# Attention's softmax reciprocals spread over the partitions: two 64-column products against one 128-column transpose

**Trace summary.** One profiled execution on the slowest core, in us unless ns is written; L12 is line 12 of the kernel. 1 busy time (PEld: TensorE's weight loads), 2 busy tenths in 40 slices (PEclk: granted clock), 3 DMA queues, 4 the chain that ended last, 5 costly groups with the idle time before them and its releaser, 6 DMA issues.

```text
span 1291.8 us, 24219 instructions
## 1 busy us (share of the span) xinstructions
PE 1206.7 (93%) x8548; PEld 1076.2 (83%) x8548; DVE 903.2 (70%) x1995; ACT 708.3 (55%) x1469; POOL 640.6 (50%) x610
## 2 busy tenths in 40 slices
PE   4565699999999999999999999999979999998998
PEld 3555699999799899889999979989867888887886
DVE  5999999989898898888898998700543543335400
ACT  4767776666677666677666666622113333333332
POOL 3666654444445445454444444422115677676833
PEclk8877899999999999999999999999979999998999
DMA  4322211411231221131141022034155045454100
GB/s 124 84 74 54 73 28 45 110 32 25 73 93 28 72 72 38 40 97 44 24 121 37 16 68 73 14 90 156 50 175 174 25 171 177 173 175 157 37 13 12
DMA packets 151283, 101.46 MB, mean 79 GB/s; under 512 B 81597, under 2 KB 130749, under 8 KB 151168
## 3 DMA queue, kind: packets, MB, share of 16 engines
q1 hardware_dynamic: 144544, 83.93, 22.5%
q0 software_dynamic: 4000, 11.28, 2.5%
q10 hardware_dynamic: 2624, 4.72, 1.0%
HBM read 90.46 MB, written 11.27 MB: 79 GB/s over the span
## 4 chain that ended last, share of the span: by engine, by line
PE 84%; DVE 2%; POOL 1%; issue 1%; ACT 0%; DVEq 0%; POOLq 0%; SPq 0%
PE mB L1246 24%; PE mB L1259 14%; PE sB L1293 7%; PE sB L1460 7%; PE mB L1460 6%; PE oB L1316 6%; PE tB L1348 6%; PE mB L1465 3%; PE sB L1465 3%; PE tB L1500 2%; PE oB L1332 1%; PE mB L1269 1%; PE tB L1209 1%; DVE e_lo L859 1%; PE oB L1452 1%
## 5 line engine op out<-in xcount | busy, mean ns | idle before, releaser
L813 DVE MAX8 top<-work 128x8 f32<-128x576 f32 x432 | 304.2, 746 | 0.0
L640 POOL TENSOR_TENSOR score<-score,under 128x576 f32<-128x576 f32 x144 | 185.4, 1287 | 233.5 <-ACT under L1084 233.3
L1246 PE MATMUL mB<-x_hi,w_hi 128*128 128x256 f32 (+1 forms) x768 | 234.2, 305 | 0.0
L1246 PE MATMUL mB<-x_hi,w_lo 128*128 128x256 f32 (+1 forms) x768 | 227.2, 296 | 0.0
L1246 PE MATMUL mB<-x_lo,w_hi 128*128 128x256 f32 (+1 forms) x768 | 227.1, 296 | 0.0
L825 DVE MATCH_REPLACE8 work<-top,work 128x576 f32<-128x576 f32 x288 | 211.8, 743 | 0.0
L1259 PE MATMUL mB<-hT,wo 128*128 128x256 f32 (+1 forms) x768 | 195.2, 406 | 0.0
L1259 PEld LDWEIGHTS mB<-hT,wo 128*128 128x128 f32 x768 | 142.0, 190 | 35.3 <-issue 0.2
L858 DVE CAST e_hi<-e_raw 128x4096 fp32r<-128x4096 f32 x16 | 48.3, 3016 | 163.0 <-SPq L606 115.9
L813 DVE MAX8 top<-score 128x8 f32<-128x576 f32 x144 | 105.9, 751 | 71.0 <-ACT score L1067 71.0
L662 POOL TENSOR_TENSOR hT<-hT,b_sb 128x256 f32<-128x256 f32 (+1 forms) x96 | 78.9, 822 | 138.3 <-ACT b_sb L1032 136.9
(11 more groups left out here) (172 smaller groups left out, 2447.6 us busy)
## 6 DMA issues: line engine op xcount, KB each, us to landing
e_raw<-in_moe_w_dram SPq DMA_DIRECT2D x16, 2048.0 KB, 12.0
wo<-in_moe_w_out_dram SPq DMA_DIRECT2D x32, 768.0 KB, 4.9
vsb<-in_v_dram SPq DMA_DIRECT2D x64, 128.0 KB, 2.6
kraw<-in_k_dram SPq DMA_DIRECT2D x32, 128.0 KB, 2.6
qraw<-in_q_dram SPq DMA_DIRECT2D x64, 64.0 KB, 2.1
rows_dram<-yrow ACTq DMA_DIRECT2D x15, 256.0 KB, 2.0
hT<-in_moe_w_a_dram SPq DMA_DIRECT2D x12, 256.0 KB, 2.9
hT<-in_moe_w_b_dram SPq DMA_DIRECT2D x12, 256.0 KB, 2.8
```

Source lines behind the costliest of these rows:

```text
L640: pool.tensor_tensor(score[:, m % RING, 0:S], score[:, m % RING, 0:S], under[:, :], ALU.subtract).then_inc(masked, 1)
L813: ins = dve.max(best8, src)
L1246: ins = pe.matmul(bank[:, 0:size], ww[:, w, kk, at], x[:, kk, 0:size], start=n == 0, stop=n == 3 * KD - 1)
```

**Old kernel.**

| what | value |
|---|---|
| time, median of 3 runs (range) | 1292.69 us (1292.48 to 1293.05) |
| profiled execution: time / span | 1293.98 us / 1291.8 us |
| granted TensorE clock, mean | 0.967 |
| TensorE matmul busy | 1206.7 us (93%) |
| TensorE weight load busy | 1076.2 us (83%) |
| VectorE busy | 903.2 us (70%) |
| ScalarE busy | 708.3 us (55%) |
| GpSimd busy | 640.6 us (50%) |
| chain that ended last | TensorE 84%, VectorE 2%, GpSimd 1% |

**Task.**

```
# q, k, v: (4, 8, 576, 64)
scores = (q @ k.T) / sqrt(64)
kth    = 32nd largest of each row
attn   = exp(where(scores >= kth, scores, -1e9) - rowmax)
attn   = attn / (sum(attn, -1) + 1e-9)
x      = attn @ v                       # heads side by side: (2304, 512)
x      = ((x @ w_a) * (x @ w_b)) @ w_out
out    = gate * (relu(x @ w1[e]) @ w2[e])   # e = argmax(x @ w_gate)
```

**Patch.** GpSimd writes each ordinary turn's two columns of reciprocals out into a tile of 128x128 (64 equal columns for each head), in the slot of the turn's product with V, and TensorE turns that tile with one transpose in place of the two products. Mixed turns keep their two products. The new tile has two buffers; the tile of the largest scores goes from six buffers to two.

```diff
-        top = sb1("top", [P, RING, TOP_K])
+        top = sb1("top", [P, 2, TOP_K])
...
+        wide_rec = sb1("wide_rec", [P, 2, P])
...
+            def widen(got):
+
+                if not last_of(got):
+                    return
+                hf, m, _ = got
+                turn, slot = turn_no(hf, m), turn_slot(m)
+                pool.wait_ge(rec_ready, turn)
+                if turn > 2:
+                    pool.wait_ge(rec_spread, turn - 2)
+                heads = 1 if TILE[m] == MIXED else 2
+                pool.tensor_copy(wide_rec[:, turn % 2, 0:heads * D].rearrange("p (a d) -> p a d", a=heads),
+                                 rec[:, slot, 0:heads].unsqueeze(2).broadcast_to([P, heads, D])).then_inc(rec_wide, 1)
+
...
                     if what:
                         lower_qk(what)
+                    widen(stage(g, s, LAG_V))
                     scale_x(spread_at(g, s))
                     hidden(dense_units(g, s), g)
...
-                best8 = top[:, r, 8 * i:8 * i + 8]
+                best8 = top[:, u, 8 * i:8 * i + 8]
...
-                        pe.wait_ge(rec_ready, turn)
-                        for a in range(2):
-                            cols = slice(a * REST, (a + 1) * REST) if mixed else slice(0, P)
-                            of = rec[:, slot, 0 if mixed else a:1 if mixed else a + 1]
-                            ins = pe.matmul(oB[a * D:(a + 1) * D, at:at + (REST if mixed else P)],
-                                            of.broadcast_to([P, D]), ident[:, cols], start=True, stop=True)
+                        if mixed:
+                            pe.wait_ge(rec_ready, turn)
+                            for a in range(2):
+                                ins = pe.matmul(oB[a * D:(a + 1) * D, at:at + REST], rec[:, slot, 0:1].broadcast_to([P, D]),
+                                                ident[:, a * REST:(a + 1) * REST], start=True, stop=True)
+                        else:
+
+                            pe.wait_ge(rec_wide, turn)
+                            ins = pe.transpose(oB[:, at:at + P], wide_rec[:, turn % 2, :], ident[:, :])
                         ins.then_inc(rec_spread, 1)
```

More of the change, by code:

```diff
@@ L284, in program @@
         rec_steps, rec_ready, rec_spread = sem("rec_steps"), sem("rec_ready"), sem("rec_spread")
+        rec_wide = sem("rec_wide")
         x_copied = sem("x_copied")
@@ L818, in take @@
                     if i == 0:
-                        dve.tensor_scalar(negm[:, r:r + 1], top[:, r, 0:1], -SCALE, None, ALU.mult
+                        dve.tensor_scalar(negm[:, r:r + 1], top[:, u, 0:1], -SCALE, None, ALU.mult
                                           ).then_inc(top_ready, 1)
                     if 8 * (i + 1) == TOP_K:
-                        dve.tensor_scalar(edge[:, r:r + 1], top[:, r, TOP_K - 1:TOP_K], STEEP, None, ALU.mult
+                        dve.tensor_scalar(edge[:, r:r + 1], top[:, u, TOP_K - 1:TOP_K], STEEP, None, ALU.mult
                                           ).then_inc(edge_ready, 1)
```

**Predicted.** The prediction took TensorE to bound the kernel from 160 to 860 us: 54 ordinary turns at 0.11 us save 6 us, with no cost for GpSimd's copies, giving 1286.4 us, range 1281.5 to 1291.0 us.

**After the run.** The kernel needs nearly the same time, 0.44% less.

The kernel with the change takes 1286.81 us (median of six runs, 1284.54 to 1288.57) against 1292.63 us for the kernel before in the same session: a ratio of 0.9956, with a 95% interval of 0.9943 to 0.9968. That is 5.8 us less (interval 4.1 to 7.4 us).

The account below looks back on a forecast made before the run.

Parts of the forecast that it names:

- TensorE bounds the stretch, and what leaves its queue leaves the time: From 160 to 860 us TensorE is busy 699.87 of 700 us; time removed there is saved unless a new wait appears.
- The size of the step: Spreading the reciprocals in an ordinary turn falls from 0.32 to 0.21 us; 54 turns save 6 us.
- 0.09 us for the change of weight width: Part of the old 0.32 us spread, read as the 64-to-128-column weight change; it stays, and if it goes 11 us are saved.
- priced the transpose by its neighbours: The new transpose was put at 0.12 us, from the five next to it taking 0.60 us.
- GpSimd's copies cost nothing: 80 added copies on GpSimd, 64 of them 128x128 at about 0.46 us, put at no cost; GpSimd idle over half the window.
- the multiplication of that size: GpSimd's existing 128x128 multiplication, from which each new copy of that size was put at about 0.46 us.
- The strongest way to the other side: Copies delay GpSimd in slots splitting q or k, TensorE waits: 29 us less 6 saved, 1316 us; chance of slower 0.06.
- The stretch before 160 us is worth little: Before 160 us TensorE has idle time, so a shorter spread there was said to save little.

**Why the prediction was right.**

The main cause of the measured 5.8 us is that TensorE, which has no idle time from 160 to 860 us, spends 0.11 us less on spreading the reciprocals in each of 54 ordinary turns (54 x 0.11 = 6 us), because an f32 transpose of 128 columns is one record where an f32 product is two. The prediction was 1286.4 us, within 1281.5 to 1291.0; the measured time is 1286.81 us.

1. *TensorE bounds the stretch, and what leaves its queue leaves the time.* Right, and shown in both directions. In the kernel after, 47 ordinary turns between slots 36 and 143 bring 5.49 - 0.24 = 5.25 us, 0.112 us each. With the transpose done twice the kernel took 1292.73 us, a ratio of 1.0004 to before: one transpose more per turn gives the whole gain back.

2. *The size of the step: the spread falls from 0.32 us to 0.09 us for the change of weight width and 0.12 us for a transpose.* Right in the sum, 0.11 us, and nearly so in its parts. The turn, from the start of the product with V to the transpose of k, was 2.07 us before and is 1.96 us now. The 0.09 us for the change from 64-column to 128-column weights did stay, but it moved. The product with V is twenty 64-column records; the old products, of 64 columns too, followed 1.15 us after its start, and the transpose follows only 1.25 us after it, 0.10 us more. The first transpose behind that gap takes 0.16 us and those after it 0.11 us each. Before, the first of the five transposes of the weights carried this extra, for the five took 0.60 us and now take 0.55 us. So 0.32 + 0.60 = 0.92 us became 0.10 + 0.16 + 0.55 = 0.81 us. The gap agrees with the Trainium skill, "TensorEngine Tiling (Array Packing)", Key Properties, by which changing the tiling mode drains TensorE.

3. *Why one transpose is cheaper than two products of 64 columns: not because it is one instruction.* The prediction priced the transpose by its neighbours and didn't ask. With the transpose replaced by one ordinary product of the same 128x128 tile, the kernel took 1295.12 us, 1.0023 of before: slower than with the two products it replaces. The old pair's four records of 64 columns start two at a time, 0.11 us apart, so that they take about as long as two records of 128 columns; the transpose is one such record. The 128-column product is two again, and behind the gap its first takes 0.21 us and its second 0.11 us. Its turn is 2.11 us long, 0.04 us more than with the pair. Had its first record taken 0.16 us, as the transpose does at that place, the two would be about equal; why it takes 0.21 us is not shown. Against the changed kernel the product costs 0.16 us per turn (from slot 36 to 143, 2.47 - 0.26 = 2.21 us over before and 5.25 us more over after, 7.46 us in 47 turns). The Trainium skill, "Perfetto Trace Analysis", Transposes, asks for the transpose instead of a standard matmul, because it skips the arithmetic. The run agrees that the transpose is cheaper, 0.16 us against 0.32 us; it doesn't show the reason. The Trainium skill, "TensorEngine Tiling (Array Packing)", Gotcha 2, says that column tiling excludes the transpose mode for FP32 input, which would be why the two heads had to be laid side by side in one tile first; no run here shows that.

4. *GpSimd's copies cost nothing.* Right. A copy takes 0.29 us, not the 0.46 us that I took from the multiplication of that size, and GpSimd has idle time to spare: before the 118 masks between 160 and 860 us it waited 184.3 us in all, 1.6 us each, nearly always for ScalarE. With every copy made four times, GpSimd's busy time rose from 657.7 to 723.9 us and the kernel took 1285.72 us, a ratio of 0.9955 to before, against 0.9956 with one copy. The strongest way to the other side, a GpSimd chain that makes TensorE wait, isn't there: TensorE's matmuls waited for the copy once, 1.7 us, while the pipeline filled.

5. *Nothing else in the change brings the gain.* With the copies and the smaller tile of largest scores kept and the old products put back, the kernel took 1293.07 us, a ratio of 1.0013 (1.0002 to 1.0024), with the slots as long as before. Whether 0.1% is lost there isn't settled; it would be a cost and no source of the gain.

6. *The stretch before 160 us is worth little.* Right: the lead at slot 36 (194 us) is 0.24 us, although 10 of the 64 ordinary turns lie before 160 us.

The two profiled executions overstate the gain, 9.4 us for 5.8. Of the 3.7 us of the spans' difference that lie behind the start of the expert layer, 2.6 us are one stretch in which 17 records took 6.56 us at a granted clock of 0.57 before and 3.92 us at 1.00 after, each following 3.4 us without work for TensorE. Nothing of the change runs there, and the lead of 5.96 us at the start of the expert layer fits the medians' 5.8 us; so I take those steps for the clock of one execution. The medians are what to go by.

**What to carry to other kernels.**

Where TensorE has no idle time, price a change by the distance between the starts of the records around it, both for what goes and for the neighbours of what comes; here this gave 0.11 us per turn to the second digit. The parts are less sure than the sum: the gap behind the 64-column records and the longer first record behind it were there before and after, at other places in the row. In f32 a transpose is one record and a product with the identity two, so here a tile laid out by an engine with room (GpSimd, 0.29 us a copy, with 1.6 us idle before a mask on average) and turned by one transpose beat the broadcast products; merely joining two 64-column products into one of 128 columns lost 2.9 us. Compare medians, and place a difference by landmarks through the trace: a lead that grows evenly belongs to the change, a single step far behind it may not.

**What the runs showed of the hardware that was not expected.**

- Behind 64-column records, an f32 product with 128-column weights was dearer than two products with 64 columns on the two halves: the turn was 2.11 us long against 2.07 us. The product's two records took 0.21 and 0.11 us, with weight loads of 189 ns; the pair's four started two at a time, 0.11 us apart, with weight loads of 137 ns.
- The transpose's weight loads of the same 128x128 f32 tile take 138 ns, those of the product 189 ns.
- Behind the 64-column records the first 128-column transpose starts 0.10 us late and takes 0.16 us instead of 0.11 us; a second one then adds only 0.11 to 0.12 us.
- GpSimd's copy of 128x128 with a broadcast source takes 0.29 us and that of 128x64 0.24 us: half the size saves only 0.05 us.
